# TensorE's attention program written out for all 16 pairs, with constant waits and fewer of them

## The diff under test

TensorE's loop over pairs 1 to 14 becomes a Python loop over all 16 pairs, so every count is a constant. In `turn` the wait on `pt_lo` goes for all but the last four steps; in `scores` the wait on `sc_read` is replaced, from the seventh score row on, by one on `pt_lo`, for the count that `turn` of the same step waited for. In `weigh` the waits on `pt_lo` go, and for the first half the one on `o_done`; in `pair` the one on `x_done` goes. Three waits are added after the last pair.

```diff
--- before.py
+++ after.py
@@ -943,14 +943,15 @@
             def scores(hp, k):
                 hh, i = divmod(k, QB)
                 g, s = 2 * hp + hh, STEPS * hp + k
-                early_pair = isinstance(hp, int) and hp == 0
                 if i == 0:
-                    if isinstance(g, int) and g == 0:
+                    if g == 0:
                         pe.wait_ge(first_lo, 2)
                     else:
                         pe.wait_ge(qk_lo, 2 * g)
-                if not (early_pair and k < 3):
+                if 3 <= s < AHEAD + 2:
                     pe.wait_ge(sc_read, s - 2)
+                elif s >= AHEAD + 2:
+                    pe.wait_ge(pt_lo, s - AHEAD - 1)
                 lhs = q_hl[hh][:, P * i:P * i + P]
                 b, at = score_bank(k), score_column(k)
                 w = width(i)
@@ -964,12 +965,12 @@
                     last = mm(o, lhs, k_ll[hh][:, c0:c1], start=False, stop=True)
                 last.then_inc(sc_ready, 1)
 
-            def turn(hp, k, first):
+            def turn(hp, k):
                 hh, i = divmod(k, QB)
                 s = STEPS * hp + k
+                if s + AHEAD >= STEPS * PAIRS:
+                    pe.wait_ge(pt_lo, s - 1)
                 pe.wait_ge(exp_done, s + 1)
-                if not (first and k < 2):
-                    pe.wait_ge(pt_lo, s - 1)
                 rows = P if i < QB - 1 else LAST
                 if rows < P:
                     pe.sem_inc(waited)
@@ -999,10 +1000,9 @@
                 g = 2 * hp + hh
                 q0, q1 = HALF * half, HALF * half + HALF
                 if j == 0:
-                    pe.wait_ge(pt_lo, QB * g + (3 if half == 0 else QB))
                     if half == 0:
                         pe.wait_ge(v_lo, g + 1)
-                    if not (isinstance(g, int) and g == 0):
+                    elif g > 0:
                         pe.wait_ge(o_done, 2 * g + half - 1)
                 last_key = (q1 - 1) // P
                 a0 = max(q0, P * j)
@@ -1012,37 +1012,36 @@
                 if j == last_key:
                     last.then_inc(pv_done, 1)
 
-            def pair(hp, first, last):
+            def pair(hp):
                 for k in range(STEPS):
-                    if k == 6 and not first:
+                    if k == 6 and hp > 0:
                         pe.wait_ge(sc_read, STEPS * hp + STEPS - 1)
                         turn_rinv(hp - 1)
-                    if k == STEPS - 1 and not first and not last:
-                        pe.wait_ge(x_done, hp)
                     if k < STEPS - AHEAD:
                         scores(hp, k + AHEAD)
-                    elif not last:
+                    elif hp < PAIRS - 1:
                         scores(hp + 1, k + AHEAD - STEPS)
-                    turn(hp, k, first)
+                    turn(hp, k)
                     for half, j in WEIGHED[k % QB]:
                         if k >= QB:
                             weigh(hp, 0, half, j)
-                        elif not first:
+                        elif hp > 0:
                             weigh(hp - 1, 1, half, j)
 
             pe.wait_ge(consts, 5)
             pe.wait_ge(dve_consts, 6)
             for k in range(AHEAD):
                 scores(0, k)
-            pair(0, True, False)
-            with pe.Fori(1, PAIRS - 1) as hp:
-                pair(hp, False, False)
-            pair(PAIRS - 1, False, True)
+            for hp in range(PAIRS):
+                pair(hp)
+            pe.wait_ge(pt_lo, QB * (HEADS - 1) + 3)
+            pe.wait_ge(o_done, 2 * HEADS - 3)
             pe.wait_ge(x_done, PAIRS - 1)
             for parts in WEIGHED[:2]:
                 for half, j in parts:
                     weigh(PAIRS - 1, 1, half, j)
             turn_rinv(PAIRS - 1)
+            pe.wait_ge(pt_lo, QB * HEADS)
             for parts in WEIGHED[2:]:
                 for half, j in parts:
                     weigh(PAIRS - 1, 1, half, j)
```

## What the kernel has to compute

```python
# q, k, v: (4, 8, 576, 64), f: (4, 8, 576); 32 heads in all
scores = q @ k.T / sqrt(D)
cum = cumsum(log(clip(f, 1e-4, 1)), axis=-1)
scores = where(causal, -1e9, scores + cum[:, None] - cum[None, :])
attn = softmax(scores)
x = (attn @ v)                      # heads side by side: (2304, 512)
x = leaky(x @ w_in) @ w_out         # (512, 2048), (2048, 512)
h = x @ w2_in                       # (512, 1024)
out = layernorm(h * softmax(h)) * g_ln @ w2_out
```

## Where the time went without the edit

| what | before |
|---|---|
| median of 3 runs | 867.58 us (867.47 to 868.04) |
| profiled execution, its own time | 867.24 us |
| span of that execution | 865.4 us |
| TensorE matmul busy (PE) | 839.2 us, 97% |
| VectorE (DVE) / ScalarE (ACT) / GpSimd (POOL) busy | 527.5 / 386.0 / 257.8 us |
| 80 to 120 us: PE / DVE / ACT / POOL busy | 39.74 / 35.40 / 36.68 / 32.29 us |
| granted TensorE clock, mean | 0.99 |

### One profiled run, no edit

The page is one execution under the profiler, slowest core; times in us unless marked ns, Lnnn a source line. Parts: engine busy times, 40 slices in busy tenths (PEclk is TensorE's granted clock), DMA queues, the critical chain, the costliest instruction groups (busy, mean ns, idle before and its releaser), DMA issues.

```text
span 865.4 us, 15815 instructions
## 1 busy us (share of the span) xinstructions
PE 839.2 (97%) x4928; PEld 767.0 (89%) x4928; DVE 527.5 (61%) x1210; ACT 386.0 (45%) x870; POOL 257.8 (30%) x272
## 2 busy tenths in 40 slices
PE   3999999999999999999999999999999999999997
PEld 2888888888799999999989999999997888888885
DVE  5798988989888644334334334343547766666663
ACT  3899999999812111111111111111126555555553
POOL 5688778887655100000000000000742111011100
PEclk9899999999989999999999999999999999999999
DMA  7666566665344200000000000000230000000000
GB/s 151 152 152 157 143 160 153 151 156 143 95 122 122 74 25 1 1 1 1 1 3 1 1 1 1 1 1 1 98 98 1 25 24 24 24 24 12 24 25 36
DMA packets 45255, 51.62 MB, mean 60 GB/s; under 512 B 22112, under 2 KB 30432, under 8 KB 45216
## 3 DMA queue, kind: packets, MB, share of 16 engines
q1 hardware_dynamic: 45216, 51.08, 22.8%
HBM read 46.28 MB, written 4.79 MB: 59 GB/s over the span
## 4 chain that ended last, share of the span: by engine, by line
PE 94%; issue 2%; ACT 1%; DVE 1%; POOL 0%; DMA 0%; ACTq 0%; DVEq 0%; POOLq 0%
PE bank L1064 23%; PE bank L1080 15%; PE bank L1116 11%; PE bank L1010 8%; PE bank L1140 8%; PE bank L1084 8%; PE bank L977 6%; PE bank L964 4%; PE bank L960 4%; PE bank L1143 4%; PE bank L1128 2%; PE bank L988 1%; PE bank L963 1%; ACT sc L535 0%; DVE gate_cum L825 0%
## 5 line engine op out<-in xcount | busy, mean ns | idle before, releaser
L609 ACT ACTIVATE slope_h<-bank 128x384 f32<-128x384 f32 x96 | 47.2, 492 | 330.5 <-PE bank L1064 330.5
L849 DVE TENSOR_TENSOR g<-bank,slope_h 128x384 f32<-128x384 f32 x96 | 53.5, 557 | 205.3 <-ACT slope_h L609 205.3
L1064 PE MATMUL bank<-xl,winh 128*128 128x384 f32 x384 | 129.1, 336 | 1.1 <-issue 1.1
L1064 PE MATMUL bank<-xh,winh 128*128 128x384 f32 x384 | 129.4, 337 | 0.8 <-issue 0.8
L1064 PE MATMUL bank<-xh,winl 128*128 128x384 f32 x384 | 129.0, 336 | 0.0
L1080 PE MATMUL bank<-gh,woutl 128*128 128x384 f32 x384 | 128.3, 334 | 0.0
L1080 PE MATMUL bank<-gh,wouth 128*128 128x384 f32 x384 | 128.3, 334 | 0.0
L535 ACT ACTIVATE sc<-sc,negmax 128x128 f32<-128x128 f32 (+4 forms) x160 | 96.0, 600 | 16.2 <-DVE negmax L741 15.0
L477 POOL TENSOR_SCALAR w2inh<-win_raw 128x512 fp32r<-128x512 f32 x8 | 5.4, 680 | 323.8 <-PE bank L1064 321.4
L741 DVE CUSTOM_DVE_ANT_0 sc<-bank,dec 128x128 f32<-128x128 f32 (+4 forms) x160 | 85.9, 538 | 21.1 <-PE bank L977 11.7
L747 DVE TENSOR_TENSOR ptl<-bank,pth 128x128 fp32r<-128x128 f32 (+4 forms) x160 | 76.8, 480 | 9.5 <-ACT pth L544 8.5
(11 more groups left out here) (105 smaller groups left out, 1776.5 us busy)
## 6 DMA issues: line engine op xcount, KB each, us to landing
qk_raw<-in_qkT SPq DMA_DIRECT2D x64, 288.0 KB, 4.3
dec<-cum_scratch SPq DMA_DIRECT2D x31, 288.0 KB, 3.3
win_raw<-in_w_in SPq DMA_DIRECT2D x24, 256.0 KB, 3.1
wout_raw<-in_w_out SPq DMA_DIRECT2D x18, 256.0 KB, 2.8
out_x<-o_t SPq DMA_DIRECT2D x18, 256.0 KB, 2.0
v_raw<-in_v SPq DMA_DIRECT2D x32, 128.0 KB, 3.1
w2out_raw<-in_w_out SPq DMA_DIRECT2D x4, 256.0 KB, 3.0
v_raw<-in_v SPq DMA_DIRECT2D x32, 16.0 KB, 2.8
```

The source lines that it names most:

```text
L1064: last = mm(o, w[:, n, k, :], x[:, k, :], start=(m == 0), stop=(m == len(passes) - 1))
```

## Expected

The prediction took attention, about 216 of 867 us, to be bound by TensorE, VectorE and ScalarE running in a ring. A loss of 3.9 us less up to 1.5 us, about 3 us, gave 870.4 us, range 864.8 to 873.5.

## On the chip

| what | before | after |
|---|---|---|
| median, 5 runs each | 867.47 us (862.30 to 868.04) | 872.58 us (870.54 to 873.64) |
| profiled execution, its own time | 867.24 us | 870.54 us |
| span of that execution | 865.4 us | 868.7 us |
| one pair in the middle of attention | 13.50 us | 14.00 us |
| first score matmul to first dense matmul | 11.1 to 241.2 us | 10.7 to 247.6 us |

What follows compares the result with a forecast made beforehand.

Steps and rivals of the forecast that it cites:

- Direction and mechanism: Attention on TensorE: scores wait for the low half of the transposed weights; slower, 870.4 us; slower by over 0.2% at 0.58.
- The size of that stop: Fourth step of a pair: scores would start at 104.87 us, 0.26 us late, recurring as 15 x 0.26 = 3.9 us.
- the delays of earlier steps: Steps before a pair's fourth: similar delays mostly absorbed by the weighing's wait at 104.00 us; no separate cost given.
- written-out code and constants are free for TensorE: TensorE's loop over pairs: register waits and the loop's edge cost nothing; 0.22 us from scores to transposes in both forms.
- the waits left out give back up to 0.1 us a pair: Attention pairs on TensorE: removing waits gains 0 to 0.1 us a pair, up to 1.5 us in all.
- The forecast's case for a faster kernel: TensorE's sequencer pays some 0.02 us for each of 17 waits a pair: 3 us less, 864.6 us; faster chance 0.24.
- the total of about 3 us: Whole kernel: 3.9 us of late scores less up to 1.5 us for waits left out, about 3 us slower.

## Review

### Why the prediction came out right, and where its sum was off

The main cause of the slowdown is one moved wait. TensorE used to wait for the low half of the transposed weights, which VectorE writes, just ahead of a step's transposes; after the change it waits for the same count ahead of that step's scores, about half a microsecond earlier, when in some steps VectorE is not done. Moved alone, in the old loop and with every other wait kept but the one it replaces, it took the pair from 13.50 to 14.00 us and the kernel from 866.74 to 872.31 us. Undone in the changed kernel (with the one further wait that it had covered), it brought the pair to 13.38 us and the kernel to 864.03 us.

- Direction and mechanism: right. The forecast was slower, 870.4 us, because the scores of a pair's fourth step would stand still until the low half is written. They do: in the changed kernel their weight load starts 0.06 us after VectorE's end, and this step loses 0.34 us.
- The size of that stop, forecast as 0.26 us, was short. The first score matmul starts 0.23 us late, near the forecast. But what the wait holds up is also its weight load, which used to run under the matmul before (it started 0.14 us ahead of its own matmul) and now does not: the spacing behind the first score matmul grew from 0.17 to 0.28 us. This stop cost the wait and 0.11 us more.
- That the delays of earlier steps would mostly be absorbed by the weighing ahead of the fourth step's scores, which waits for VectorE anyway, held for one of them and failed for the other; this is the step of the sum that was mis-sized. With the wait moved alone, the third step's scores lose 0.20 us, and that weighing gives 0.20 us back. In the tenth step nothing behind it has slack: 0.28 us a pair, which the forecast put at nothing. Together with the 0.34 us of the fourth it makes the 0.62 us between 13.38 and 14.00 us. Undoing the move in these two steps (fourth and tenth) alone took the pair from 14.00 to 13.59 us; the rest of the way to 13.38 us lies in the eight other steps.
- That written-out code and constants are free for TensorE: right for the pairs. Written out and nothing else, the pair stayed at 13.50 us.
- That the waits left out give back up to 0.1 us a pair, 1.5 us in all: right in size, but not in this kernel. With the moved wait put back they are worth 0.12 us a pair (13.50 to 13.38). Beside the moved wait they brought nothing: with it moved and all those waits kept the pair took 14.00 us as well. What TensorE gains ahead of a stop it then stands still longer: its idle time before the scores' load is about 0.17 us in the tenth step and 0.24 us in the fourth with those waits kept, 0.25 and 0.30 us without them. The forecast's case for a faster kernel priced each wait at 0.02 us, a figure that no row gave; with the moved wait put back six waits a pair are gone, and two of them gave 0.06 us each, the others nothing.
- That the total of about 3 us came as near as it did, with the medians 5.1 us apart, was luck: two errors of opposite sign. The pairs cost 14 x 0.50 = 7.0 us, not 3; the profiled execution shows 3.2 us less in the first dense stage, where the forecast had nothing. There the kernel before ran 4 us at the granted clock's lower level and stood idle for 1.8 us, and the changed kernel ran at the upper level and stood idle for 0.8 us. How the other executions split has no trace.

### What to carry to other kernels

A wait that covers another is free only if it stands no earlier in the program than the need: before moving one, compare the end of what it waits for with the start of the first instruction behind it, and on TensorE with that of the weight load, which runs under the matmul ahead. Look at each step of a repeating pattern, and for each late one ask what behind it already waits; only that slack absorbs. The best form here was to leave out the waits that others cover and leave the remaining one where it was: 13.38 us a pair against 13.50 before. The whole kernel does not show that gain by itself: it took 864.03 us in this form and 864.13 us with the program written out and every wait kept.

### What the runs showed of the hardware

- In these runs a wait that was met cost TensorE nothing, except where it shared its place with one that blocks. In the kernel before, a weight load of the weighing waits for two counts of VectorE; the one for the sum of the output halves stands in TensorE's queue as an instruction of its own, 51 ns long, ahead of the load, and TensorE resumed 0.12 us after VectorE's end. With only that wait left there is no such instruction, and TensorE resumed after 0.06 us; leaving out the waits at the other places changed no spacing of the pair by over 0.012 us. Written out with both waits kept, and so without register arithmetic, the pair kept its 13.50 us. That line of the kernel before (durations in ns as minimum, median, maximum, then first and last start):

```profile
L1006 PEldq EVENT_SEMAPHORE  x34: 51/51/51, 36.4 to 238.5; - x34
```

The Trainium skill, "Perfetto Trace Analysis", section "Identifying Dependency Chains", says that instructions which wait on several engines may have such instructions put ahead of them; this trace shows one where both waits are on one engine, VectorE. Here its price was 0.06 us where the wait blocked.

- Register arithmetic for 14 iterations and the loop's edge cost the pair nothing that the trace resolves, 13.50 us in either form: on TensorE the loop and its written-out form keep one pace in this kernel.
- The granted clock's lower level at the end of attention was of unequal length in these profiles: about 10 us before, 3.5 us after. It followed idle time on TensorE in both (1.12 us up to 234.7 us before, 1.06 us up to 244.1 us after). Why it lasted longer before was not tried.
